# A triangular inverse built by halves in VectorE's elimination, and idle TensorE products left out

## The edit

The 32 columns of the inverse are split in two halves of HC = 16. For j from 0 to 14 one step now does column j of the first half (all rows below it) and column 16 + j of the second half's own triangle, as two products and two additions. Step 15 does column 15 with its rows in two parts. Steps 16 to 30 then multiply the lower left 16 x 16 block (which the diagonal block's inverse must still be applied to) in place, from the last row upwards: step k's product is issued before the addition of the step before. Step 31 scales the second half's columns by `cneg`, which so far had ones on the diagonal, and does the last addition. GpSimd sets these ones when it clears `tt`. An inversion has 95 elimination instructions, against 119 (116 products and additions, and three fused ones). The lists of which step falls in which chunk are changed, the warm-up products' start (WARM_AT) is moved, `small` lies elsewhere in memory, and `keep_warm(1)` is left out before the second and the last part of M's product over `w_in` (two products of 256 columns in all: the first stood behind `if k:` in a loop over two values of k).

```diff
 XW = DM + 1
 GA = 10
 QR, PR = 12, 12
-WARM_AT = 8 + 4 * 23
+WARM_AT = 86
 TURN_AT = {NCH - 10: (None, None, 0), NCH - 9: (1, 2, 3), NCH - 8: (4, 5, 6), NCH - 7: (7, 8, 9), NCH - 6: (10, 11, 12),
            NCH - 5: (13, 14, 15), NCH - 4: (16, 17, 18), NCH - 3: (19, 20, None), NCH - 2: (21, None, None),
...
 TURNS_V = NCH - 6
 SCALE_V = NCH - 3
-MASKED_AT = {0: CR, 4: CR + 1, 9: CR + 2, 14: CR + 3, 18: CR + 4, 22: CR + 5}
-ELIMINATE = ((range(3, 11), range(11, 13)), (range(13, 19), range(19, 21)), (range(21, 26), range(26, 28)),
-             (range(28, C - 1), range(0, 3)))
+MASKED_AT = {0: CR, 4: CR + 1, 8: CR + 2, 12: CR + 3, 17: CR + 4, 24: CR + 5}
+HC = C // 2
+STEPS = C
+ELIMINATE = ((range(2, 9), range(9, 11)), (range(11, 18), range(18, 23)), (range(23, 29), range(29, 30)),
+             (range(30, STEPS), range(0, 2)))
 EG = 4
 NEG = NE // EG
...
         gc = st("gc", 16, [P, 2, C, CR, NG])
         dct = [st("dct0", 24, [P, CR, C, NG]), st("dct1", 133, [P, CR, C, NG])]
         beta = st("beta", 28, [P, NR, C])
-        tmp = st("tmp", 28.75, [P, 2, 9 * 16])
-        small = {n: st(n, 29.875 + i / 8, [P, C]) for i, n in enumerate(("nsq", "rt", "rh", "n1", "n2", "n3", "cb", "cneg"))}
+        tmp = st("tmp", 28.75, [P, 3 * 240])
+        small = {n: at(n, FRONT + 15 + i / 8, [P, C]) for i, n in enumerate(("nsq", "rt", "rh", "n1", "n2", "n3", "cb", "cneg"))}
         pd = st("pd", 32, [P, PR, NG, C])
         kq = st("kq", 44, [P, QR, 2, NPAIR, C])
         kn = st("kn", 124, [P, 3, NG, D])
...
         def ring(c):
             return (c + CR) % QR
+        def diagonal(t):
+            return t[:].rearrange("p a b -> p (a b)")[:, 0:C * C:C + 1]
         def by_blocks(t):
...
                               pattern=[[-1, P]], channel_multiplier=1).then_inc(s_ident, 1)
             eng.wait_ge(s_ident, 1)
             eng.memset(x[:, :, DM:XW], 1.0).then_inc(s_ones, 1)
-            for t in tt:
-                eng.memset(t[:], 0.0).then_inc(z_tt, 1)
+            def cleared(n, t):
+                eng.memset(t[:], 0.0).then_inc(z_t, 1)
+                eng.wait_ge(z_t, n + 1)
+                eng.memset(diagonal(t)[:, HC:C], 1.0).then_inc(z_tt, 1)
+            for n, t in enumerate(tt):
+                cleared(n, t)
             eng.memset(ones[:], 1.0).then_inc(s_one, 1)
             for c in range(NCH):
                 r = c // CR
                 if c % CR == 0 and 2 <= r + 2 < NR:
                     eng.wait_ge(v_d, r + 1)
-                    eng.memset(tt[r % 2][:], 0.0).then_inc(z_tt, 1)
+                    cleared(r + 2, tt[r % 2])
             eng.wait_ge(p_z, 2 * NCH)
             eng.memset(slot_t[:], 0.0).then_inc(z_slot, 1)
...
             eng.wait_ge(v_sot, NEG)
             for k in range(KT - 1):
-                if k:
-                    keep_warm(1)
                 eng.wait_ge(s_win[k], DMA)
                 for i in range(NMB):
                     eng.matmul(bk[7][NS * i:NS * i + NS, :], so_t[:, k], by_blocks(win[:, k])[:, :, i],
                                start=(k == 0), stop=False, skip_group_check=True)
-            keep_warm(1)
             for h in range(2):
                 eng.wait_ge(s_win[KT - 1 + h], DMA)
                 for i in range(NMB):
...
             def scales(r):
                 eng.wait_ge(a_rt, 2 * r + 2)
                 eng.wait_ge(s_beta, DMA)
                 eng.wait_ge(z_tt, r + 1 if r >= 2 else 2)
...
                     n, m = rows.stop - rows.start, cols.stop - cols.start
                     eng.tensor_tensor(nm[:, rows, cols], gt[:, rows, cols], cneg[:, cols].unsqueeze(1).broadcast_to([P, n, m]),
                                       ALU.mult).then_inc(v_c, 1)
-                eng.tensor_copy(tt[r % 2][:].rearrange("p a b -> p (a b)")[:, 0:C * C:C + 1], cneg[:]).then_inc(v_c, 1)
+                eng.tensor_copy(diagonal(tt[r % 2])[:, 0:HC], cneg[:, 0:HC]).then_inc(v_c, 1)
                 chain.n += 3
                 if r >= 3:
                     eng.wait_ge(a_nv, CR * (r - 2))
                 eng.transpose(nn[:, r % 3], n3[:]).then_inc(v_n, 1)
                 chain.wait()
-            def eliminate(r, j):
-                t, w = tt[r % 2], j + 1
-                if j >= C - 3:
-                    for i in range(j + 1, C):
-                        chain.wait(C - 2 - j)
-                        eng.scalar_tensor_tensor(t[:, i, 0:w], t[:, j, 0:w], nm[:, j, i:i + 1], t[:, i, 0:w], ALU.mult,
-                                                 ALU.add).then_inc(v_c, 1)
-                        chain.n += 1
-                    return
-                mid = (j + 1 + C + 1) // 2
-                parts = [p for p in ((j + 1, mid), (mid, C)) if p[0] < p[1]]
-                back = len(parts) - 1
-                def prod(lo, hi):
-                    return tmp[:, int(lo != j + 1), 0:(hi - lo) * w].rearrange("p (a b) -> p a b", b=w)
-                for lo, hi in parts:
-                    chain.wait(back)
-                    eng.tensor_tensor(prod(lo, hi), nm[:, j, lo:hi].unsqueeze(2).broadcast_to([P, hi - lo, w]),
-                                      t[:, j:j + 1, 0:w].broadcast_to([P, hi - lo, w]), ALU.mult).then_inc(v_c, 1)
+            def eliminate(r, step):
+                t = tt[r % 2]
+                def link(ins):
+                    ins.then_inc(v_c, 1)
                     chain.n += 1
-                for lo, hi in parts:
-                    chain.wait(back)
-                    eng.tensor_tensor(t[:, lo:hi, 0:w], t[:, lo:hi, 0:w], prod(lo, hi), ALU.add).then_inc(v_c, 1)
-                    chain.n += 1
+                def times(at, rows, cols, by, row):
+                    n, w = rows.stop - rows.start, cols.stop - cols.start
+                    prod = tmp[:, at:at + n * w].rearrange("p (a b) -> p a b", b=w)
+                    chain.wait(1)
+                    link(eng.tensor_tensor(prod, by.unsqueeze(2).broadcast_to([P, n, w]),
+                                           t[:, row:row + 1, cols].broadcast_to([P, n, w]), ALU.mult))
+                    return rows, cols, prod
+                def plus(rows, cols, prod):
+                    chain.wait(1)
+                    link(eng.tensor_tensor(t[:, rows, cols], t[:, rows, cols], prod, ALU.add))
+                def upward(k):
+                    return times(240 * (k % 3), slice(k + 1, C), slice(0, HC), t[:, k + 1:C, k], k)
+                def upward_plus(k):
+                    n = C - 1 - k
+                    at = 240 * (k % 3)
+                    plus(slice(k + 1, C), slice(0, HC), tmp[:, at:at + HC * n].rearrange("p (a b) -> p a b", b=HC))
+                if step < HC - 1:
+                    j, w = step, step + 1
+                    first = times(0, slice(w, C), slice(0, w), nm[:, j, w:C], j)
+                    second = times(HC * HC, slice(HC + w, C), slice(HC, HC + w), nm[:, HC + j, HC + w:C], HC + j)
+                    plus(*first)
+                    plus(*second)
+                elif step == HC - 1:
+                    mid = HC + HC // 2
+                    last = times(0, slice(mid, C), slice(0, HC), nm[:, step, mid:C], step)
+                    others = times(HC * HC // 2, slice(HC, mid), slice(0, HC), nm[:, step, HC:mid], step)
+                    plus(*last)
+                    plus(*others)
+                elif step < STEPS - 1:
+                    k = C + HC - 2 - step
+                    upward(k)
+                    if k < C - 2:
+                        upward_plus(k + 1)
+                else:
+                    chain.wait(1)
+                    link(eng.tensor_tensor(t[:, HC:C, HC:C], t[:, HC:C, HC:C], cneg[:, HC:C].unsqueeze(1).broadcast_to([P, HC, HC]),
+                                           ALU.mult))
+                    upward_plus(HC)
             def inverted(r):
                 chain.wait()
...
             squares(0)
             masked(CR - 1)
             scales(0)
-            for j in range(C - 1):
+            for j in range(STEPS):
                 eliminate(0, j)
                 if j in MASKED_AT:
                     masked(MASKED_AT[j])
-                if j == C - 6:
+                if j == STEPS - 4:
                     scale_v(0)
                     right_side(0, 0)
             inverted(0)
```

More of the change, by code:

```diff
@@ L250, in program @@
         s_wo = [sem(f"s_wo{i}") for i in range(PARTS)]
-        z_s, z_zb, z_tt, s_pool, s_mask, s_table, s_ident, s_ones, s_one, z_slot, z_rr = sems(
-            "z_s z_zb z_tt s_pool s_mask s_table1 s_ident s_ones s_one z_slot z_rr")
+        z_s, z_zb, z_t, z_tt, s_pool, s_mask, s_table, s_ident, s_ones, s_one, z_slot, z_rr = sems(
+            "z_s z_zb z_t z_tt s_pool s_mask s_table1 s_ident s_ones s_one z_slot z_rr")
         p_g0, p_g, p_k, p_q, p_z, p_s, p_y = sems("p_g0 p_g p_k p_q p_z p_s p_y")
```

## What the kernel has to compute

```python
k_n = k / (np.linalg.norm(k, axis=-1, keepdims=True) + 1e-06)
state = np.zeros((B, H, D, D))                    # 4, 8, 48, 48
for t in range(S):                                # 768 tokens
    kt, vt, bt = k_n[:, :, t], v[:, :, t], beta[:, :, t, None]
    y[:, :, t] = np.einsum('bhd,bhde->bhe', q[:, :, t], state)
    v_old = np.einsum('bhde,bhd->bhe', state, kt)
    state = state + bt[:, :, :, None] * np.einsum('bhd,bhe->bhde', kt, vt - v_old)
x = moe(y, phi, w1, w2)                           # 3072 x 384
h = x @ w_in                                      # x is c @ slot_out, so h is c @ (slot_out @ w_in) = c @ M
return (h * sigmoid(1.702 * h)) @ w_out
```

## Where the time went without the edit

| | before |
|---|---|
| median of 3 runs | 498.95 us (497.72 to 500.39) |
| the profiled execution's own time | 499.79 us |
| span of the profile | 498.1 us |
| busy: PE, DVE, ACT | 449.5, 357.9, 311.1 us |
| chain that ended last, by engine | PE 62%, DVE 28%, ACT 5% |
| of it L1176 and L1181 (the elimination) | 9% and 8% |
| L1176 tmp, x348 | 71.8 us, 248 ns mean |
| L1181 tt, x348 | 72.2 us, 249 ns mean |
| attention, roughly | 0 to 230 us of the span |

### One profiled run, no edit

How to read it: one execution, slowest core, us unless ns; L and a number is a source line. 1 busy time by engine, 2 the same in 40 slices (tenths; PEclk the granted TensorE clock), 3 DMA queues, 4 the chain that set the end, 5 groups by cost and what they waited for, 6 DMA issues and landing times.

```text
span 498.1 us, 16851 instructions
## 1 busy us (share of the span) xinstructions
PE 449.5 (90%) x6924; PEld 333.5 (67%) x6924; DVE 357.9 (72%) x1179; ACT 311.1 (62%) x699; POOL 8.2 (2%) x20
## 2 busy tenths in 40 slices
PE   7657687978788899998999999999999999999997
PEld 5534465655665666664344788888788888887885
DVE  4998999999999998444651887666565656665662
ACT  2215498888889898774361776655656556556553
POOL 2000000000000000000000000000000000000000
PEclk9999799999999999998999999999999999999999
DMA  5901245566643333798998000100100100100001
GB/s 196 403 19 57 64 142 161 178 188 188 197 143 115 128 118 111 247 319 288 379 407 317 0 1 0 64 0 2 63 0 1 62 0 21 42 0 35 29 1 63
DMA packets 28405, 59.14 MB, mean 119 GB/s; under 512 B 3504, under 2 KB 11696, under 8 KB 28080
## 3 DMA queue, kind: packets, MB, share of 16 engines
q1 hardware_dynamic: 28336, 58.16, 34.2%
HBM read 53.43 MB, written 4.72 MB: 117 GB/s over the span
## 4 chain that ended last, share of the span: by engine, by line
PE 62%; DVE 28%; ACT 5%; issue 4%; DVEq 0%; ACTq 0%
PE bank L870 13%; PE bank L871 13%; PE bank L877 12%; DVE tmp L1176 9%; DVE tt L1181 8%; PE bank L837 4%; PE bank L572 3%; DVE rr L1109 2%; PE bank L760 2%; PE bank L735 2%; ACT zb L884 2%; PE bank L542 2%; ACT state L884 2%; DVE gt L1126 2%; PE bank L531 1%
## 5 line engine op out<-in xcount | busy, mean ns | idle before, releaser
L870 PE MATMUL bank<-g_h,wo_h 128*128 128x512 f32 x288 | 112.9, 392 | 0.1
L1390 DVE TENSOR_TENSOR g_l<-g,g_h 128x512 fp32r<-128x512 f32 x96 | 66.6, 693 | 64.5 <-ACT g_h L884 64.5
L871 PE MATMUL bank<-g_h,wo_l 128*128 128x512 f32 x288 | 112.1, 389 | 0.0
L884 ACT ACTIVATE g_h<-g 128x512 fp32r<-128x512 f32 x96 | 60.7, 633 | 69.2 <-DVE g L1385 69.1
L877 PE MATMUL bank<-g_l,wo_h 128*128 128x512 f32 x270 | 75.8, 389 | 0.0
L1385 DVE TENSOR_TENSOR g<-bank,sig 128x512 f32<-128x512 f32 x96 | 66.3, 691 | 13.1 <-ACT sig L1049 7.5
L884 ACT ACTIVATE zb<-bank 32x192 f32<-32x192 f32 x192 | 61.7, 321 | 19.8 <-PE bank L572 17.9
L1181 DVE TENSOR_TENSOR tt<-tt,tmp 128x126 f32<-128x126 f32 (+21 forms) x348 | 72.2, 249 | 0.0
L1176 DVE TENSOR_TENSOR tmp<-nm,tt 128x126 f32<-128x126 f32 (+21 forms) x348 | 71.8, 248 | 0.0
L1049 ACT ACTIVATE sig<-bank 128x512 f32<-128x512 f32 x96 | 57.2, 596 | 16.6 <-PE bank L837 15.9
L870 PEld LDWEIGHTS bank<-g_h,wo_h 128*128 128x128 f32 x288 | 54.0, 188 | 14.2 <-ACT res L884 2.6
(11 more groups left out here) (148 smaller groups left out, 455.3 us busy)
## 6 DMA issues: line engine op xcount, KB each, us to landing
slice<-in_w SPq DMA_DIRECT2D x48, 256.0 KB, 3.4
slice<-in_w SPq DMA_DIRECT2D x28, 384.0 KB, 5.9
kq<-in_kq_t SPq DMA_DIRECT2D x12, 512.0 KB, 6.6
kq<-in_kq_t SPq DMA_DIRECT2D x24, 256.0 KB, 3.0
vn<-in_v_nat SPq DMA_DIRECT2D x24, 192.0 KB, 3.3
out_t<-res SPq DMA_DIRECT2D x18, 256.0 KB, 2.0
kn<-in_k_nat SPq DMA_DIRECT2D x23, 192.0 KB, 2.7
wo<-in_w_out SPq DMA_DIRECT2D x4, 768.0 KB, 11.2
```

Of the source, the lines that this page charges most:

```text
L870: eng.matmul(acc[d][:], wo_h[:, f, cols], g_h[:, f % GR], start=(f == 0), stop=False)
L871: eng.matmul(acc[d][:], wo_l[:, f, cols], g_h[:, f % GR], start=False, stop=False)
L884: return eng.activation(out, src, ACT.Copy)
L1390: eng.tensor_tensor(g_l[:, f % GR], g[:, f % GR], g_h[:, f % GR].bitcast(F32), ALU.subtract).then_inc(s_gl, 1)
```

## Measured

New time over old: 0.9914, so faster.

| | before | changed | ratio, 95% interval |
|---|---|---|---|
| median | 498.95 us (497.72 to 500.39, 7 runs) | 494.90 us (492.93 to 495.92, 7 runs) | 0.9914 (0.9889 to 0.9938) |
| the same two, measured again | 499.13 us (11 runs) | 493.59 us (492.12 to 496.02, 6 runs) | 0.9896 (0.9871 to 0.9920) |
| profiled execution, own time | 499.79 us | 495.64 us | |
| span of the profile | 498.1 us | 493.9 us | |

The changed kernel is faster by 0.9 to 1.0%: 4.1 us in the first comparison, 5.5 us in the second. Both intervals lie clear of 1.

What follows compares the result with a forecast made beforehand. VectorE was taken to bound the attention's chunks 0 to 15. Terms 1.6 + 3.6 + 0 + 1.3 made 6.5 us off 498.95, or 492.5; a little back for `w_in` waits gave 493.5 us, 490.5 to 497.5 in 8 of 10 cases.

Steps and rivals of the forecast that it cites:

- 1 us taken back: M's stage: a little taken back for waits on `w_in`, moving the forecast from 492.5 to 493.5 us.
- An instruction costs 65 to 90 ns, an element 0.8 to 1.0 ns; so 1.6 us per inversion: VectorE's inversion: 24 fewer instructions give 1.6 to 2.2 us, further elements take about 0.4 back; 1.6 of some 19 us.
- Inversion 0 is paid in full, 1.6 us: Ahead of all chunks: inversion 0's whole saving shortens the kernel, 1.6 us.
- Inversions 1 to 4 are paid in part, 0.9 us each, since shorter fillings bring 0.7 us of new idle time: Attention rounds: two of four fillings between right-side halves get shorter, 0.7 us new idle; 0.9 times 4, 3.6 us.
- Inversion 5 gives nothing: Chunks full of TensorE's and ScalarE's transposes: inversion 5's saving brings nothing.
- The two idle products in M's stage give 1.3 us: M's stage: two idle products on the chain, 0.63 us each, give 1.3 us if `w_in` has landed.
- A fall of the clock as the way to lose: M's stage: clock falls without idle products, with costly wide strided instructions and TensorE waiting: about 502 us; slower by over 0.5%, 0.06.
- At most until TensorE's own work fills the period: Chunks 0 to 15: shorter inversion shortens the period up to TensorE's work; TensorE busy 25.8, VectorE 30.1 of 31 us.

Runs made afterwards that it cites:

- longer fillings: The changed kernel with only the lists of elimination steps per filling changed, no arithmetic: 489.76 us (0.9803); again on one chip 489.71 us, beside the changed kernel's 493.59.

## Looking back

### Why the prediction was right, and where its terms were off

The prediction said 493.5 us: a sum of 6.5 us gained, less 1 us taken back. The changed kernel took 494.9 us against 499.0 and, measured again, 493.6 against 499.1. The main cause is what it named: VectorE's inversion has 24 fewer instructions, and each costs about 70 ns on top of its elements, in a stretch of the kernel that VectorE bounds. With the inversion changed alone, both idle products kept, the kernel took 495.6 us, against 499.6 beside it.

- *An instruction costs 65 to 90 ns, an element 0.8 to 1.0 ns; so 1.6 us per inversion.* Right for the instruction; the element's price lies a little above its range, and the 1.6 us was a little high. With 16 wide instructions cut in two, inversion 0 grew by 1.13 us, which is 71 ns each. With 720 more elements in the same instructions it grew by 0.77 us, 1.07 ns each. The prices make 24 x 0.071 - 350 x 0.00107 = 1.3 us; the profile shows 1.4 us (22.69 to 21.28). The Trainium skill, "Vector Engine (DVE) Microarchitecture Reference", section 5.2, gives about 75 ns per instruction after overlap and 1.0417 ns per column, measured on far wider instructions. The trace agrees, with 71 ns on instructions of 64 to 240 elements and 1.07 ns on those of 31 to 272.
- *Inversion 0 is paid in full, 1.6 us.* Right in kind; it measured 1.4 us.
- *Inversions 1 to 4 are paid in part, 0.9 us each, since shorter fillings bring 0.7 us of new idle time.* The mechanism was right and its size too small. VectorE stood idle 0.77 + 0.48 = 1.25 us per round ahead of the second right sides, 0.29 us before: 0.96 us new, not 0.7. So a full round gained 0.58 us, and the first, which begins with the kernel's first chunks, 1.0 to 1.1 us. Together, in the changed kernel's second profile, which has no clock fall between the chunks, the four gained 2.8 us of the 3.6.
- *Inversion 5 gives nothing.* Right: from the end of inversion 4 to the experts' first product the changed kernel took 74.1 us, before 74.0.
- *The two idle products in M's stage give 1.3 us.* 1.5 us, as the products between them also run closer. The idle products went without a wait for `w_in` in their place. So the 1 us taken back for such waits had no ground. The four terms measured 1.4 + 2.8 + 0 + 1.5 = 5.7 us, not 6.5, and the 1 us covered this excess: that 493.5 came so near to 493.6 is luck in part, the sum by itself said 492.5. Left out of the kernel before alone, they made it 497.8 us against 499.6.
- *A fall of the clock as the way to lose.* It was expected in M's stage, where the granted clock stayed at full. It came where it wasn't expected, at the end of a round: in the changed kernel's first profile the chunk ahead of chunk 12 took 9.33 us instead of 7.9, with a granted clock of 0.57 over 4 us of it; in the second profile it took 7.91 us. This 1.4 us is the size of the distance between the two medians, 494.9 and 493.6, but only the profiled executions show where a clock fell. That the medians differ for this reason isn't shown.
- *At most until TensorE's own work fills the period.* Right as a limit, and the prediction didn't say how near it was. A round took 31.05 us before, 30.46 with the change. With the same instructions spread over the fillings otherwise a round takes 29.07 us and the kernel 489.8. With a further 6 us of VectorE's work left out, nearly all of it behind the middle of the round, that half still took 14.4 us, and the chain runs over TensorE there. In the first half VectorE stayed busy for 14.54 of 14.62 us, so TensorE's limit for a whole round isn't known. The changed arithmetic thus had at least 2 us a round within reach and its lists took 0.6 of it. Better lists for the old inversion were not tried; VectorE was busy 30.15 of its 31.05 us a round, so by my estimate they could have given at most 0.9 us.

### What to carry to other kernels

When an algorithm is rewritten to fewer and wider instructions, price both terms from the distance between starts, not from durations: the mean duration rose here while the time fell. In an engine that alternates between work others wait for and its own background work, the background work is filling as well. After a rewrite, count what each wait has for filling: two short fillings cost 1.0 of the 1.5 us that each inversion had saved, and moving three steps to them and a fourth to another filling gained about as much again (3.9 us with both kernels on one chip, 5.1 us across two groups) as the new algorithm had (4.0 us). Idle products, put in to keep TensorE's clock up, are pure length where the data is already there and the clock stays at full without them, as for the two left out here; look in the chain for what follows them without a wait. Four more left out took 0.5 us off the chain in the profile, which the medians (489.7 and 489.9 us) don't show.

### What the runs showed of the hardware that wasn't expected

- TensorE's clock falls at the end of a round in some executions: between chunks 11 and 12, and once between 7 and 8, a chunk of 6.9 to 7.9 us took 8.75 to 9.93 us. From 131 to 137 us the granted clock was 0.53 to 0.76 in the profiles with the later fall. A fall needn't cost anything: in the kernel with the wide instructions cut in two the clock was 0.50 from 79 to 82 us, inside chunk 4, and this chunk took 7.81 us beside 7.79 a round later at full clock. The fall was seen in one of two profiles of the changed kernel and in five of six profiles of the faster complete kernels (longer fillings or another order of VectorE's work), and in none of the six others. What sets it off stays open. A pause of TensorE of the same 1.49 us was followed by a fall in one profile and not in another, and another fall came behind a pause of 0.80 us. Moving some 1.8 us of VectorE's work (103.38 to 105.19 us in the changed kernel's profile) from ahead of the round's first right side to behind it didn't prevent it.
- That pause itself comes shortly before chunk 12, in the middle of a group of independent products, at the same product (24 of 32 done) in every profile, and lasts 0.52 to 1.49 us. No releaser is shown for it. What TensorE waits for there wasn't tested.
- From 12 to 37 us the granted clock was 0.52 in one profile of the changed kernel and 1.00 in the other, and just so, 0.53 and 1.00, in the two with longer fillings. The elimination began 0.8 us earlier in the two with the low clock, and inversion 0 took 21.3 us in all four: VectorE bounds that stretch, and TensorE at its lower level of 1.2 GHz cost nothing there. A kernel's mean clock (0.954 to 0.986 in the changed kernel's first runs) therefore says little of its time.
